# Delta-rule attention ahead of a two-stage MoE on one core: norms of six chunks on TensorE, an earlier start of chunk 0, filler products, and two substitutions with alternating operations

## The chip, the cores and the metric

The kernel runs on one core of a Trainium2 chip. The metric is the device time of the whole program in microseconds. Engines are named as in the profile: PE (TensorE), DVE (VectorE), ACT (ScalarE), POOL (GpSimd) and SP, which issues the DMAs.

## The reference

Three parts run one after the other: a delta-rule attention, a routed MoE and a gated MLP. Only the first is touched by the change.

```python
batch, n_heads, seq, head_dim = (4, 8, 768, 48)
k_n = k / (np.linalg.norm(k, axis=-1, keepdims=True) + 1e-06)
for t in range(S):
    y[:, :, t] = einsum('bhd,bhde->bhe', q_t, state)
    v_old = einsum('bhde,bhd->bhe', state, k_n_t)
    state = state + beta_t * einsum('bhd,bhe->bhde', k_n_t, v_t - v_old)
```

The 24 blocks of 128 rows that this gives (3072 tokens of 384 channels) then go through routing, eight experts and the gated MLP.

## The kernel before, in words

All of it stands in the function `attention`, whose lines are those of the profile below number 680. The 768 positions are cut into 12 chunks of 64 (c = 0 to 11), and the 32 heads of the batch lie as 16 pairs u, two heads on the two halves of the partitions. Within a chunk the recurrence is a triangular system, whose inverse is built for two chunks together, a pair j = c // 2:

- **gram** (PE, L570): 16 products of 64 x 128 for half of a chunk's heads (g = 2c + a), keys against keys and queries. **gram_out** (DVE, L464) multiplies the result by a mask MB from POOL (L263) into QA. The mask needs the inverse norms of the keys: squares on ACT (L330), sums on DVE (L444), root on ACT (L335), and four short operations on DVE, `scales` (L449 to L452).
- **steps** (DVE, L475 to L485): a transpose of QA into W, then 30 steps of a forward substitution, each a product (L481) and a sum (L483) that depends on it, and the next step depends on both. **finish** (DVE): W transposed into P (L497) and then into T (L500).
- **z_part** (PE, L579) needs T of the pair, **x_part** (PE, L588) needs P. Between and behind them stand the products of the chunk itself: value part (L624), state part (L634), query part (L645), P times R (L658), the state's update (L668), the output (L676), with copies out of PSUM by ACT between them, and transposes and logits for the routing (L596, L602). A chunk needs the state that the chunk before it leaves.

Each engine runs its list in the order in which the Python loops write it. DVE interleaves a pair's substitution with gram_out, sums and scales of later chunks by the function `advance`, which takes operations from the generator `steps` until an estimated time is used up. `s_quiet` is a counter by which DVE tells POOL when a long operation begins, and POOL's `window()` waits for it. SP loads keys of six chunks ahead (kq, 1 MB a chunk in two transfers), keys by token (ktok) and values (vt), 0.39 MB each; loads of later chunks wait for signs of progress.

Semaphores that the text speaks of: s_inv (T written), s_q (count of gram_out), s_nrm (roots done).

Of the kernel before, what the change touches and what calls it, by code (L numbers as in the profile page):

```python
# [17 lines left out]
C = 64  # L18
# [5 lines left out]
EARLY = 8  # L24
DM = H * D
# [19 lines left out]
def attention(nc, kq_d, ktok_d, vtok_d, beta_d, wroute_d, x_d, logits):  # L45

    with ExitStack() as ctx:
# [12 lines left out]
        W = sb("W", [128, BLK, BLK])  # L60
        tmp = sb("tmp", [128, 256])
        MB = sb("MB", [128, 2, NP, C])
        sq = sb("ksq", [128, 4, NP, D])
# [7 lines left out]
        minus = sb("minus", [128, 128])  # L71
        mup = sb("mup", [128, C])
# [21 lines left out]
        s_zero = sem("s_zero")  # L94
        s_zp = sem("s_zp")
        s_sq = sem("s_sq")
        s_red = sem("s_red")
# [69 lines left out]

        @block.sync
        def _(sp):
# [19 lines left out]
            for c in range(2):  # L189
                load_kt(c)  # L190
            sp.dma_start(beta[:], beta_d).then_inc(s_beta, 16)
            for c in range(2):
                for part in range(2):
                    load_kq(c, part)
            for c in range(2):
                load_kt(c + 2)
            for c in range(2):
# [4 lines left out]
            sp.dma_start(wr[:], wroute_d).then_inc(s_wr, 16)  # L202
            sp.wait_ge(s_q, 4)
            for part in range(2):
                load_kq(3, part)
            for c in range(4, 6):
                load_kt(c)
            sp.wait_ge(s_win, 1)
# [4 lines left out]
            for c in range(6, KTRING):  # L213
                load_kt(c)
# [20 lines left out]
        def _(pool):  # L235
            nc.gpsimd.memset(mup[:], 1.0)
# [49 lines left out]
            for c in range(2):  # L286
                values(c)
                keys(c)
            for c in range(2, 4):
                window()  # L290
                for a in range(2):
                    mask(c, a)
# [30 lines left out]
        def _(act):  # L323
            def squares(j):
                for i in range(2):
                    c = 2 * j + i
                    act.wait_ge(s_kt[c % KTRING], 16 * (c // KTRING + 1))
                    if j >= 2:
                        act.wait_ge(s_red, c - 3)
                    nc.scalar.activation(sq[:, c % 4], ktok[:, c % KTRING], ACT.Square).then_inc(s_sq, 1)  # L330

            def root(j):
                cols = slice(2 * j * NP, 2 * j * NP + 2 * NP)
                act.wait_ge(s_red, 2 * j + 2)
                nc.scalar.activation(nrm[:, cols], n2[:, cols], ACT.Sqrt).then_inc(s_nrm, 1)  # L335
# [8 lines left out]
            def first_block(c):  # L344
                act.wait_ge(s_inv, c // 2 + 1)
# [17 lines left out]

            def turn(h):
# [9 lines left out]
            squares(0)  # L374
            root(0)
            squares(1)
            diagonal(0)
            diagonal(1)
            root(1)
            squares(2)  # L380
            squares(3)
            first_block(0)
            z_out(0)
            diagonal(2)
            diagonal(3)
            root(2)
            for c in range(NC):
                act.wait_ge(s_rf, c + 1)
                for p in range(2):
                    nc.scalar.copy(R[:, :, p], pieces(pY[:, p, 0:DM])).then_inc(s_r, 1)  # L390
# [3 lines left out]
                if c // 2 + 3 < NC // 2:  # L394
                    if c % 2:
                        root(c // 2 + 3)
                    elif c:
# [14 lines left out]
                for a in range(2):  # L412
                    h = 2 * c + a
                    if h >= 4:
                        act.wait_ge(s_st[h % 4], h // 4 * 16)
                    nc.scalar.copy(xs[:, h % 4].rearrange("p (two x) -> p two x", two=2),
                                   pY[:, :, a * 4 * D:a * 4 * D + 4 * D]).then_inc(s_y, 1)
                if c + 1 < NC:
# [10 lines left out]
        def _(dve):  # L429
            n = [0]  # L430

            def link(ins):
                n[0] += 1
                ins.then_inc(s_chain, 1)
                dve.wait_ge(s_chain, n[0])

            v = nc.vector

            def sums(j, signal=False):
                for c in (2 * j, 2 * j + 1):  # L440
                    dve.wait_ge(s_sq, c + 1)
                    if signal and c == 2 * j:
                        dve.sem_inc(s_quiet, 1)
                    v.reduce_sum(n2[:, c * NP:c * NP + NP], sq[:, c % 4], AX.X).then_inc(s_red, 1)  # L444

            def scales(j):
                cols = slice(2 * j * NP, 2 * j * NP + 2 * NP)
                dve.wait_ge(s_nrm, j + 1)
                link(v.tensor_scalar(nrm[:, cols], nrm[:, cols], EPS, None, ALU.add))  # L449
                link(v.reciprocal(rr[:, cols], nrm[:, cols]))  # L450
                link(v.tensor_tensor(nbb[:, cols], mbeta[:, cols], rr[:, cols], ALU.mult))
                link(v.tensor_tensor(nbb[:, cols], nbb[:, cols], rr[:, cols], ALU.mult))  # L452
                dve.sem_inc(s_sc, 1)
# [13 lines left out]
            def steps(j, signal=False):  # L467
                c = 2 * j
                s = c % KRING
                dve.wait_ge(s_dq, c + 2)  # L470
                if j:
                    dve.wait_ge(s_inv, j)
                if signal:
                    dve.sem_inc(s_quiet, 1)
                v.transpose(W[:], QA[:, s:s + 2, :, 0, 0:BLK].rearrange("p s u i -> p i (s u)")).then_inc(s_win, 1)  # L475
                dve.wait_ge(s_win, j + 1)
                yield 2.0
                for i in range(1, BLK - 1):
                    w = BLK - 1 - i
                    t = tmp[:, 0:i * w].rearrange("p (w k) -> p w k", k=i)  # L480
                    link(v.tensor_tensor(t, W[:, i + 1:BLK, i:i + 1].broadcast_to([128, w, i]),  # L481
                                         W[:, i:i + 1, 0:i].broadcast_to([128, w, i]), ALU.mult))
                    link(v.tensor_tensor(W[:, i + 1:BLK, 0:i], W[:, i + 1:BLK, 0:i], t, ALU.add))  # L483
                    yield 0.32 + 0.0022 * i * w
# [993 lines left out]
```

## Time and profile before

| | us |
|---|---|
| three runs, median (lowest, highest) | 973.02 (969.2, 978.98) |
| the profiled execution, its time | 973.0 |
| the profiled execution, its span | 971.1 |
| attention, from the start to the routing's first operation | 291.0 |
| mean granted clock of PE over the span | 0.911 |

The span is from the first to the last instruction of one execution. PEclk is the granted clock of PE: 1.00 is 2.4 GHz, 0.50 is 1.2 GHz. Busy times of PE stand with it, since a product takes about twice as long at the lower level. A row of the timeline has start, length, engine, line, operation, what it writes and reads, how many were merged, and in brackets the idle time before it with what ended it ("issue" is a wait for nothing that the profile shows).

### The profile page before, as it was taken

The page shows a single profiled execution, that of the slowest core. Times are in us where ns is not written, and L with a number is a line of the kernel's source. Part 1 is how long each engine was busy: PE and PEld are TensorE (multiplying, and loading weights), DVE is VectorE, ACT ScalarE, POOL GpSimd, SP SyncE. Part 2 cuts the span into 40 slices and gives each one's busy share as a digit, 9 for nine tenths or more (in the row PEclk, how much of TensorE's full clock was granted, in tenths as well). Part 3 has the DMA queues.
Part 4 walks back from the last instruction along what each step waited for, and adds up shares of the span by engine and source line. Part 5 has one row for each costly group of instructions (what it writes and reads, how often), then busy time and mean ns, then how long its engine had stood idle before and what let it go on. Part 6 is the DMA issues. An engine that isn't in the chain of part 4 may idle for free. (4 is left out here: it accounts for less than half of the span.)

```text
span 971.1 us, 22712 instructions
## 1 busy us (share of the span) xinstructions
PE 836.7 (86%) x9706; PEld 749.8 (77%) x9706; DVE 472.5 (49%) x876; ACT 353.9 (36%) x620; POOL 127.8 (13%) x148
## 2 busy tenths in 40 slices
PE   4077899899992499999739999999999999999996
PEld 3066778788872499999728898888888888888885
DVE  5978979997008256666525543223223223233222
ACT  3134455554531245555344532422322232132111
POOL 5111231322000223424300000000000000000000
PEclk9579779997865699999959999999999999999999
DMA  8304222211103596666520002002002001001001
GB/s 292 151 28 141 83 86 84 70 54 35 36 18 131 205 363 233 212 221 225 179 98 1 1 1 65 1 1 66 1 1 65 0 0 32 0 0 32 1 1 33
DMA packets 23152, 78.78 MB, mean 81 GB/s; under 512 B 3456, under 2 KB 12800, under 8 KB 20384
## 3 DMA queue, kind: packets, MB, share of 16 engines
q1 hardware_dynamic: 20064, 63.04, 19.6%
q0 software_dynamic: 2432, 7.47, 2.3%
q10 hardware_dynamic: 576, 7.08, 1.8%
q8 instruction: 65, 1.06, 0.4%
q14 instruction: 15, 0.12, 0.0%
HBM read 64.99 MB, written 12.58 MB: 80 GB/s over the span
## 5 line engine op out<-in xcount | busy, mean ns | idle before, releaser
L1387 PE MATMUL pg<-xT,wg 128*128 128x512 f32 x648 | 164.7, 397 | 1.7 <-DVE xT L1319 1.7
L1371 PE MATMUL po<-wo,hh 128*128 128x384 f32 x864 | 163.7, 337 | 0.1
L1329 DVE TENSOR_TENSOR hf<-pv,sil 128x512 f32<-128x512 f32 x72 | 49.8, 691 | 226.8 <-PE pv L1387 200.9
L1387 PE MATMUL pv<-xT,wv 128*128 128x512 f32 x648 | 158.7, 389 | 0.0
L1371 PEld LDWEIGHTS po<-wo,hh 128*128 128x128 f32 x864 | 153.2, 188 | 5.6 <-DVE hh L1331 0.4
L1387 PEld LDWEIGHTS pv<-xT,wv 128*128 128x128 f32 x648 | 121.7, 188 | 26.1
L1387 PEld LDWEIGHTS pg<-xT,wg 128*128 128x128 f32 x648 | 121.1, 190 | 26.3 <-DVE xT L1319 3.0
L1280 ACT CAST hh<-hf 128x512 fp32r<-128x512 f32 x72 | 44.7, 621 | 151.4 <-DVE hf L1329 151.4
L1276 ACT ACTIVATE sil<-pg 128x512 f32<-128x512 f32 x72 | 43.2, 600 | 151.1 <-PE pg L1387 151.1
L1331 DVE TENSOR_TENSOR hh<-hf,hh 128x512 fp32r<-128x512 f32 x72 | 49.8, 692 | 49.4 <-ACT hh L1280 49.4
L1123 PE MATMUL ph<-xh,w1h 128*128 128x256 f32 x576 | 71.8, 285 | 2.1 <-DVE xh L1075 2.1
L1123 PEld LDWEIGHTS ph<-xh,w1h 128*128 128x128 f32 x576 | 71.3, 192 | 2.5 <-issue 2.5
L1136 PE MATMUL py<-w2h,eh 128*128 128x384 f32 x384 | 68.6, 336 | 2.7 <-DVE w2h L1067 2.7
L1136 PEld LDWEIGHTS py<-w2h,eh 128*128 128x128 f32 x384 | 66.2, 188 | 2.9 <-issue 2.9
L481 DVE TENSOR_TENSOR tmp<-W 128x30 f32<-128x30 f32 (+9 forms) x180 | 62.2, 346 | 6.0 <-DVE nbb L452 0.3
L483 DVE TENSOR_TENSOR W<-W,tmp 128x30 f32<-128x30 f32 (+9 forms) x180 | 60.5, 336 | 6.2
L579 PE MATMUL pzx<-T,QA 32*32 32x32 f32 x768 | 17.1, 201 | 38.2 <-DVE T L500 31.7
L570 PE MATMUL pB<-kq 64*64 64x128 f32 x640 | 29.3, 328 | 21.7 <-DMA kq<-in_kq 13.9
L579 PEld LDWEIGHTS pzx<-T,QA 32*32 32x32 f32 x768 | 15.2, 116 | 39.6 <-DVE T L500 32.1
L263 POOL TENSOR_TENSOR MB<-mup,nbb 128x512 f32<-128x512 f32 x24 | 24.7, 1042 | 127.9 <-DVEq L462 56.2
L570 PEld LDWEIGHTS pB<-kq 64*64 64x64 f32 x640 | 23.2, 164 | 23.3 <-issue 19.4
L1082 DVE SCALAR_TENSOR_TENSOR eh<-ph,eh 128x512 fp32r<-128x512 f32 x32 | 21.9, 687 | 32.0 <-ACT eh L1035 32.0
(191 smaller groups left out, 1026.8 us busy)
## 6 DMA issues: line engine op xcount, KB each, us to landing
w1s<-in_w SPq DMA_DIRECT2D x9, 1536.0 KB, 6.9
w2s<-in_w SPq DMA_DIRECT2D x9, 1536.0 KB, 6.4
kq<-in_kq SPq DMA_DIRECT2D x12, 512.0 KB, 6.5
ktok<-in_ktok SPq DMA_DIRECT2D x12, 384.0 KB, 5.3
vt<-in_vtok SPq DMA_DIRECT2D x12, 384.0 KB, 3.2
kq<-in_kq SPq DMA_DIRECT2D x24, 192.0 KB, 3.3
x<-xs SPq DMA_DIRECT2D x24, 192.0 KB, 2.1
xt<-x SPq DMA_DIRECT2D x6, 768.0 KB, 4.8
```

The lines of the kernel that those rows point to most:

```text
L481: link(v.tensor_tensor(t, W[:, i + 1:BLK, i:i + 1].broadcast_to([128, w, i]), W[:, i:i + 1, 0:i].broadcast_to([128, w, i]), ALU.mult))
L483: link(v.tensor_tensor(W[:, i + 1:BLK, 0:i], W[:, i + 1:BLK, 0:i], t, ALU.add))
L570: ins = nc.tensor.matmul(bank[tokens(u, e), parity(u), u % 4 * 2 * C:u % 4 * 2 * C + 2 * C], kq[half(e), s, u, 0:C], kq[half(e), s, u], st ...
L579: ins = nc.tensor.matmul(pzx[high(t), u * BLK:u * BLK + BLK], QA[low(t), c % KRING, u, 0, BLK:C], T[low(t), c % 2 * NP + u], start=True, s ...
L1123: ins = nc.tensor.matmul(ph[f][:, j * UNIT:(j + 1) * UNIT], w1h[a][:, w], xh[b][x][:, k], start=(k == 0 and n == 0), stop=(k == KD - 1 and ...
L1136: ins = nc.tensor.matmul(py[j][:, 0:DM], hh[a][:, k, m], w2h[w][:, k * DM:(k + 1) * DM], start=(k == 0 and n == 0), stop=(k == K1 - 1 and ...
L1276: nc.scalar.activation(sil[:], pg[f % 2][:], ACT.Silu).then_inc(s_sil, 1)
L1280: nc.scalar.copy(hh2[f % 2][0][:], hf[:]).then_inc(s_hhi, 1)
L1329: v.tensor_tensor(hf[:], pv[f % 2][:], sil[:], ALU.mult).then_inc(s_hf, 1)
L1331: v.tensor_tensor(hh2[f % 2][1][:], hf[:], hh2[f % 2][0][:].bitcast(F32), ALU.subtract).then_inc(s_hlo, 1)
L1371: ins = nc.tensor.matmul(po[j][:, 0:DM], a[:, j * 128:(j + 1) * 128], w[:, f, :], start=(f == 0 and n == 0), stop=(f == K2 - 1 and n == 2))
L1387: ins = nc.tensor.matmul(ps[:], a[:, k, c], x[:, k, :], start=(k == 0 and n == 0), stop=(k == KD - 1 and n == 2))
```

## The change

Seven edits, all in `attention`:

1. **Norms of chunks 0 to 5** no longer come from ktok. ACT squares the keys as they lie in kq (128 x 1024 for a chunk), PE sums over the channels by 32 products with a column of ones (`norm`), and ACT takes the root out of PSUM. ACT's squares and DVE's sums of chunks 0 to 5 go; chunks 6 to 11 keep them.
2. **Loads**: SP no longer waits for progress in the first loads, and all six kq chunks are issued ahead of wr and of all ktok and vt but two of each.
3. **T before P** in `finish`; `first_block` and `x_part` wait for P by a semaphore of its own, s_pt.
4. **Chunk 0 early**: its value, state and query part and ACT's copy of R come ahead of z_part(0), and the gram_outs of chunks 2 and 3 are put between the steps of pair 0.
5. **Two buffers** W and tmp; pair 1's substitution begins in the last third of pair 0's, and `advance(first, 1000.0, work)` takes one operation of each in turn. Pair 0's early steps alternate in the same way with the scales of chunks 4 and 5.
6. **Fillers**: products of a 128 x 128 tile of ones with a 128 x 384 tile of ones into pX, read by nobody: 4 at the start, 16 ahead of z_part(0), and 3 at the end of each odd chunk ahead of z_part of the next, at five places.
7. POOL's masks, values and keys are put in the order that goes with it.

```diff
-            sp.wait_ge(s_q, 1)
-            for part in range(2):
-                load_kq(2, part)
...
+            for c in range(4):
                 for part in range(2):
                     load_kq(c, part)
             for c in range(2):
                 load_vt(c)
                 load_kt(c)
             for c in range(4, KRING):
                 for part in range(2):
                     load_kq(c, part)
+            sp.dma_start(wr[:], wroute_d).then_inc(s_wr, 16)
+            for c in range(2, KTRING):
+                load_kt(c)
...
+            def key_squares(c):
+                act.wait_ge(s_kq[c], 32)
+                if c >= 2:
+                    act.wait_ge(s_nf, c - 1)
+                nc.scalar.activation(by_channel(c), kq[:, c, :, 0:C], ACT.Square).then_inc(s_nk, 1)
...
-                v.transpose(P[:, s:s + 2, :, BLK:C].rearrange("p s u i -> p i (s u)"), W[:])
+                v.transpose(T[:].rearrange("p u k -> p k u"), X[:].rearrange("p i k -> p k i")).then_inc(s_inv, 1)
                 if signal:
                     dve.sem_inc(s_quiet, 1)
-                v.transpose(T[:].rearrange("p u k -> p k u"), W[:].rearrange("p i k -> p k i")).then_inc(s_inv, 1)
+                v.transpose(P[:, s:s + 2, :, BLK:C].rearrange("p s u i -> p i (s u)"), X[:]).then_inc(s_pt, 1)
...
+            def warm_up(count):
+                for i in range(count):
+                    nc.tensor.matmul(pX[:, 0:DM], dense[:, 0:128], dense[:], start=True, stop=True)
+
+            def norm(c):
+                pe.wait_ge(s_nk, c + 1)
+                for u in order:
+                    for e in range(2):
+                        o = DM + c * 8 + place(u).start // D
+                        ins = nc.tensor.matmul(pS[tokens(u, e), parity(u), o:o + 1], by_channel(c)[half(e), u],
+                                               dense[half(e), 0:1], start=True, stop=True)
+                ins.then_inc(s_nf, 1)
...
+            value_part(0)
+            state_part(0)
+            query_part(0)
+            warm_up(WARM_FIRST)
+            z_part(0)
...
+                if c % 2 and c + 1 < NC:
+                    pe.wait_ge(s_xe, 2 * c)
+                    warm_up(WARM_PAIR)
                 if c + 1 < NC:
                     z_part(c + 1)
```

DVE's start, before:

```order
L510 MEMSET pS 128x512 x2
L513 TENSOR_SCALAR mbeta<-beta 128x192
L444 TENSOR_REDUCE n<-ksq 128x16 x2
L449 TENSOR_SCALAR nrm<-nrm 128x32
L450 RECIPROCAL rr<-nrm 128x32
L451 TENSOR_TENSOR nbb<-mbeta,rr 128x32
L452 TENSOR_TENSOR nbb<-nbb,rr 128x32
L464 TENSOR_TENSOR QA<-pB,MB 128x1024
```

DVE from the end of pair 0's first steps on, with the change (L512 is gram_out, L524 the transpose into W, L532 and L536 the two operations of a step; those of pair 1 are the small ones):

```order
L512 TENSOR_TENSOR QA<-pY,MB 128x1024
L532 TENSOR_TENSOR tmp<-W 128x240
...
L536 TENSOR_TENSOR W<-W,tmp 128x13x18
L524 STREAM_TRANSPOSE W<-QA 128x1024
L532 TENSOR_TENSOR tmp<-W 128x228
L532 TENSOR_TENSOR tmp<-W 128x30
L536 TENSOR_TENSOR W<-W,tmp 128x12x19
L536 TENSOR_TENSOR W<-W,tmp 128x30
L532 TENSOR_TENSOR tmp<-W 128x220
L532 TENSOR_TENSOR tmp<-W 128x58
```

The sums of the first pairs are gone, the gram_outs of chunks 2 and 3 stand inside pair 0, and 24 operations of pair 1 stand between the last 24 of pair 0, ahead of T.

PE's start with the change (L638 filler, L631 gram, L645 norm, L656, L667 and L675 value, state and query part, L685 z_part):

```order
L645 MATMUL pS<-dense,ksq 64x1 x64
L631 MATMUL pY<-kq 64x128 x16
...
L631 MATMUL pB<-kq 64x128 x16
L656 MATMUL pY<-vt,minus 128x384 x2
L667 MATMUL pY<-St,kq 64x48 x32
L675 MATMUL pY<-St,kq 64x48 x32
L638 MATMUL pX<-dense 128x384 x16
L685 MATMUL pzx<-T,QA 32x32 x32
L695 MATMUL pzx<-P,Zs 32x32 x32
L631 MATMUL pB<-kq 64x128 x16
```

All nine grams and three parts of chunk 0, with 16 fillers behind them, now stand ahead of the first z_part; before, three grams and these parts stood behind it.

## Rows read from the trace of the kernel before

**Rows 1.** Busy time by engine (windows), attention from pair 1's T on.
```profile
core 0: us, PE busy (x) PEld busy (x) DVE busy (x) ACT busy (x) POOL busy (x), PEclk, DMA share, GB/s
99.00:291.00 192.00, 177.40 (x5108) 153.53 (x5108) 124.25 (x281) 94.61 (x204) 37.62 (x31) 0.82 0.19 59
```

**Rows 2.** Timeline: T of pair 0, z_parts of chunks 0, 1, 2, 8, 9, the end of attention.
```profile
47.45 1.98 DVE L500 STREAM_TRANSPOSE T<-W 128x1024 f32<-128x1024 f32 x1
49.48 1.92 PE L579 MATMUL pzx<-T,QA 32*32 32x32 f32 x64 [25.84 <-DVE T L500]
...
75.08 1.20 PE L579 MATMUL pzx<-T,QA 32*32 32x32 f32 x64
...
98.98 1.92 PE L579 MATMUL pzx<-T,QA 32*32 32x32 f32 x64 [5.84 <-DVE T L500]
...
212.04 0.66 PE L579 MATMUL pzx<-T,QA 32*32 32x32 f32 x29
...
227.14 1.20 PE L579 MATMUL pzx<-T,QA 32*32 32x32 f32 x64
...
290.97 0.35 DVE L811 TENSOR_REDUCE mx<-logits 128x24 f32<-128x192 f32 x1 [52.05 <-PEq L47]
```

**Rows 3.** Timeline: the first load, ACT's square, DVE through pair 0 and sums.
```profile
3.75 0.84 ACT L330 ACTIVATE ksq<-ktok 128x768 f32<-128x768 f32 x1 [0.33 <-DMA ktok<-in_ktok]
10.63 1.98 PE L570 MATMUL pB<-kq 64*64 64x128 f32 x32 [10.63 <-DMA kq<-in_kq]
22.22 0.18 DVE L449 TENSOR_SCALAR nrm<-nrm 128x32 f32<-128x32 f32 x1
23.39 0.21 DVE L481 TENSOR_TENSOR tmp<-W 128x30 f32<-128x30 f32 x1 [0.15 <-DVE nbb L452]
...
32.62 0.41 DVE L481 TENSOR_TENSOR tmp<-W 128x238 f32<-128x238 f32 x1
...
45.40 0.09 DVE L485 MEMSET W<- 128x32 f32 x1
...
55.77 1.80 DVE L444 TENSOR_REDUCE n<-ksq 128x16 f32<-128x768 f32 x2
```

**Rows 4.** Windows: what the DMAs moved (last column GB/s), at the start.
```profile
0.00:10.60 10.60, 0.00 (x0) 0.00 (x0) 3.96 (x9) 3.40 (x5) 4.66 (x14) 1.00 0.79 262
22.00:34.00 12.00, 1.64 (x40) 1.40 (x32) 10.71 (x35) 1.73 (x3) 0.00 (x0) 0.64 0.98 376
```

**Rows 5.** Timeline, DVE: a gram_out, independent neighbours, dependent neighbours.
```profile
85.60 1.22 DVE L464 TENSOR_TENSOR QA<-pB,MB 128x1024 f32<-128x1024 f32 x1
...
296.71 0.17 DVE L832 COPY cum<-tot 128x8 f32<-128x8 f32 x1
296.79 0.34 DVE L833 TENSOR_TENSOR cum<-tot 128x184 f32<-128x184 f32 x1
...
299.10 0.17 DVE L808 CAST ints<-pad 128x8 int32<-128x8 f32 x1
299.30 0.17 DVE L809 TENSOR_SCALAR ints<-ints 128x8 int32<-128x8 int32 x1
```

**Rows 6.** Timeline, PE: 128x384 products at either clock, one wait for gram_out.
```profile
79.01 1.56 PE L624 MATMUL pY<-vt,minus 128*128 128x384 f32 x4
...
104.04 2.91 PE L624 MATMUL pY<-vt,minus 128*128 128x384 f32 x4
...
189.53 0.67 PE L658 MATMUL pB<-R,P 64*64 64x48 f32 x16 [1.01 <-DVE QA L464]
```

**Rows 7.** Windows: stretches at the lower clock (PEclk is the third column from the right).
```profile
94.90:108.20 13.30, 9.22 (x156) 7.14 (x158) 12.09 (x23) 2.55 (x5) 6.40 (x5) 0.50 0.08 30
142.80:149.20 6.40, 6.40 (x80) 4.38 (x74) 5.24 (x14) 1.99 (x5) 1.04 (x1) 0.50 0.01 3
231.60:248.20 16.60, 16.45 (x365) 15.06 (x368) 6.68 (x14) 4.52 (x11) 5.77 (x4) 0.50 0.01 2
265.70:285.60 19.90, 19.75 (x358) 16.92 (x354) 0.00 (x0) 6.54 (x14) 0.00 (x0) 0.50 0.01 2
```

More of the change, by code:

```diff
@@ L235, in _ @@
         def _(pool):
+            nc.gpsimd.memset(dense[:], 1.0).then_inc(s_dense, 1)
             nc.gpsimd.memset(mup[:], 1.0)
@@ L285, in _ @@
                     mask(c, a)
[L286 to L289, printed above, removed]
+            for a in range(2):
+                mask(2, a)
+            for a in range(2):
                 window()
-                for a in range(2):
-                    mask(c, a)
+                mask(3, a)
+            window()
+            values(0)
+            window()
+            keys(0)
+            window()
+            values(1)
+            window()
+            keys(1)
+            window()
             for a in range(2):
@@ L362, in x_out, with residual @@
                 ins.then_inc(s_p, 1)
+            def residual(c):
+                act.wait_ge(s_rf, c + 1)
+                for p in range(2):
+                    nc.scalar.copy(R[:, :, p], pieces(pY[:, p, 0:DM])).then_inc(s_r, 1)
             def turn(h):
@@ L417, in _ @@
                                    pY[:, :, a * 4 * D:a * 4 * D + 4 * D]).then_inc(s_y, 1)
+                if not c:
+                    root(3)
                 if c + 1 < NC:
@@ L518, in _ @@
                     gram_out(c, a)
-            sums(1)
+            scales(1)
             work = steps(0)
+            advance(work, 7.0, scale_ops(2))
+            for a in range(2):
+                gram_out(2, a, True)
+            advance(work, 4.0)
+            for a in range(2):
+                gram_out(3, a, True)
+            advance(work, 3.0)
+            first, work = work, steps(1, True)
             advance(work, 1.0)
-            scales(1)
-            advance(work, 1000.0)
+            advance(first, 1000.0, work)
             finish(0, True)
-            for c in range(2, 4):
-                for a in range(2):
-                    gram_out(c, a)
-            sums(2)
-            work = steps(1)
-            advance(work, 1.0)
-            scales(2)
-            advance(work, 1.0)
             gram_out(4, 0)
@@ L549, in _ @@
                     finish(c // 2 + 1, True)
+                if not c:
+                    gram_out(5, 1)
                 if c + 4 < NC:
@@ L604, in logit @@
                 ins.then_inc(s_lf, 1)
+            pe.wait_ge(s_dense, 1)
+            warm_up(WARM_START)
             pe.wait_ge(s_zero, 1)
             pe.wait_ge(s_const, 5)
-            for g in range(6):
+            gram(0)
+            norm(0)
+            norm(1)
+            gram(1)
+            norm(2)
+            gram(2)
+            norm(3)
+            for g in range(3, 6):
                 gram(g)
-            z_part(0)
+            norm(4)
+            norm(5)
             for g in range(6, 9):
                 gram(g)
+            value_part(0)
[3 more added lines that the diff above has]
+            z_part(0)
             pe.wait_ge(s_wr, 16)
@@ L640, in _ @@
                     turn(2 * c - 2)
-                pe.wait_ge(s_r, 2 * c + 2)
-                for u in order:
-                    for e in range(2):
-                        ins = nc.tensor.matmul(pY[half(e), parity(u), place(u)], kq[half(e), sk, u, C:2 * C],
-                                               own(St, half(e), u), start=(u in (0, 4)), stop=False,
-                                               skip_group_check=True)
-                ins.then_inc(s_y1, 1)
+                if c:
+                    query_part(c)
                 if c:
```

196 lines of the change are left out of this document (122 added, 74 removed).

## The prediction, made before the changed kernel was run

> **What bounds the kernel now.** Read the windows by stage first, then the timeline of PE, then what its waits name. In the attention from pair 1's T to the routing (99 to 291 us), PE is busy 177.4 of 192.0 us at a mean clock of 0.82, DVE 124.3 [rows 1]. So PE's own list sets the end there. Ahead of it DVE does: PE sits idle for 25.84 us before z_part(0) starts at 49.48 and for 5.84 us before z_part(2) at 98.98, both until a T of DVE [rows 2]. The later z_parts shown have no such bracket [rows 2], so DVE delivers in time, without much to spare. Two things can therefore shorten the attention: z_part(2) earlier, and PE's list of chunks 2 to 11 shorter, which is a question of the clock. Stretches at 1.2 GHz are 13.3, 6.4, 16.6 and 19.9 us long [rows 7], and two more look like the 6.4 us one. A chunk without any took 227.14 - 212.04 = 15.1 us [rows 2]. What follows the attention is the same code, and I carry it over unchanged.
>
> **When pair 0's steps begin.** The scales of chunks 4 and 5 are now taken in turn with the first steps, and DVE waits for their root there. That root needs all six kq chunks in SBUF. Queued up to the last are 7.96 MB (beta 0.10, six kq of 1.05, four of 0.39). By 10.6 us 262 x 10.6 = 2.78 MB had moved, and in a full queue 376 GB/s [rows 4]: 10.6 + 5.18/0.376 = 24.4 us. Transfers overlap, though: when the first kq had landed at 10.63 [rows 3], 1.92 MB were queued up to it and 2.78 had moved. The same excess gives 26.7; I take 25.5. A square of 1024 columns is 0.84 x 1024/768 = 1.1 [rows 3], a norm (64 tiny products in the trace) is bounded by a z_part, 1.20 at the upper clock and 1.92 at the lower [rows 2], and the root takes half a microsecond. Steps begin at **28.5** (27 to 31) instead of 23.39 [rows 3]. The masks of chunks 0 and 1 also come later, since the first root now waits for two kq, but that ends before 28.5. The sums that DVE loses (0.9 each [rows 3]) are covered by this wait and are worth nothing at the start.
>
> **T of pair 0.** From the first step to the end of T: 60 operations of pair 0, 22.0 (23.39 to 45.40 [rows 3]); 24 of pair 1, 9.2 (23.39 to 32.62 [rows 3]); four gram_outs of chunks 2 and 3 of 1.15 (1.22 [rows 5] less some overlap), 4.6; two transposes of 1.98 [rows 2], 4.0; four operations of scales, 1.2 (22.22 to 23.39 [rows 3]); memset 0.2. Against it the alternation. In the trace an independent neighbour starts 0.08 us after a 0.17 us operation, a dependent one 0.20 us after it [rows 5], so 0.12 us per operation. Over 48 alternated steps and some 8 with scales that is 6.7. Total 34.5, so T is done at **63.0**, 13.6 later than before. T now comes ahead of P, a transpose of the same size, so the 2 us of P no longer stand in front of it.
>
> On the alternation the Trainium skill, page "VectorE: DVE Perf Modes", section "The DRAIN you can't avoid", speaks against the change: the next operation does not start until the pipeline is empty, with or without semaphores. The rows disagree with it (0.08 against 0.20), and I go by them; by that rule the saving would be 0.
>
> **z_part(0) and the 16 fillers.** values(0) on POOL starts with gram_out(3,0): 28.5, 18 step operations and the scales 6.7, two gram_outs, ten operations 4.3, so about 42, and 1.5 for itself. The value part is 1.5 or 2.9 us [rows 6], the state part about a z_part, 1.2 or 1.9 [rows 2], the query part up to twice that, and ACT's copy between them 0.9: about 6 us at the upper and 9.5 at the lower clock. A 128x384 product is two records, 0.37 us each at the upper and 0.71 at the lower clock (1.56 and 2.91 for four [rows 6]). So 16 fillers cost 11.9 or 22.7 us. They end at 61.4 if PE is warm throughout and at 76 if it never gets warm. I take a warm-up on the way: z_part(0) at **65**. The four at the start and the six norms run while PE had been idle.
>
> **Chunks 0 and 1.** A chunk without a cold stretch took 15.1 us from z_part to z_part [rows 2]. Chunk 0 has value, state and query part already behind it, 4.6 at that clock, so 10.5 are left (before it was 75.08 - 49.48 = 25.6, with three grams and waits in it): z_part(1) at 75.5. The gram of chunk 4's second half comes behind z and x, near 69.7, and DVE has both gram_outs of chunk 4 in a row, so it idles some 3.7 us for it. Then DVE: gram_out 1.15, 36 operations of pair 1, 12.8 (32.62 to 45.40 [rows 3]), two sums 1.8, gram_out, scales, T 2.0. T of pair 1 is done at **90**, 9 earlier. Chunk 1 took 98.98 - 5.84 - 75.08 = 18.1 us of PE before, 15.1 would be warm [rows 2]; I take 16.6, and 2.2 for three fillers. **z_part(2) at 94.3**, PE arriving after DVE, 4.7 us earlier than before.
>
> **Chunks 2 to 11.** Before: 290.97 - 98.98 = 192.0 us. (a) No idle wait for T ahead of z_part(2), so the clock need not fall as at 94.9. The stretch reached to 108.2 [rows 7], 9.2 us of work at half speed: -4.6. (b) Four more groups of three fillers, 2.2 each at the upper clock: +8.8 (17.2 at the lower). (c) A stretch of 6.5 us (190.6 to 197.1, like the 6.4 us row) lies behind a 1.01 us wait for a gram_out [rows 6]. DVE is further ahead now: -1.0 and -3.3. (d) The stretch at 142.8 [rows 7] begins right behind z_part(4), where a filler now stands: -3.2. (e) The two longest stretches, 16.6 and 19.9 us [rows 7], lie among chunks 9 to 11. All six average 11.5; if these two shrank to that, PE would gain 6.7, and I count half, 3.4. Sum 192.0 - 4.6 + 8.8 - 4.3 - 3.2 - 3.4 = 185.3. DVE went from T of pair 1 to T of pair 4 within the 113.1 us from z_part(2) to z_part(8) (98.98 to 212.04 [rows 2]), so that T comes at 203 or sooner. PE's z_part(8) by the terms above: 94.3 + 113.1 + 6.6 - 12.1 = 201.9. The two are level, and DVE may cap a larger gain.
>
> End of attention 94.3 + 185.3 = 279.6 instead of 291.0: **-11.4 us**. The profiled execution had 973.0 with a span of 971.1, and the median of the runs is the same 973.0, so the forecast is **961.6**.
>
> **The rivals.** What counts is how much of the cold time goes, so the cases are ordered by that. About 1% (9.7 us) is what a measurement of this kernel can tell from no change.
> - *Fillers hold the clock nearly everywhere.* z_part(2) at 92.8, then 192.0 - 4.6 + 8.8 - 1.0 less half of 55.8 us of stretches (27.9) = 167.3: end at 260, **942**. For it: after the dense stretch at 104.04 the clock rose within 4 us [rows 6, 7]. Against it: the two long stretches were not ended by a dense value part in them. Chance 0.17.
> - *The lead is used up by the fillers.* z_part(2) at 95.7, the stretches only move elsewhere: 95.7 + 192.0 - 4.6 + 8.8 = 291.9, **974**; with (c) and (d) alone 966. For it: PE is busy throughout the long cold stretches (16.45 of 16.60 [rows 7]), so idle time is not what keeps the clock low. Chance 0.25.
> - *Alternating saves nothing*, as the rule above says. T of pair 0 at 69.7, z_part(0) 4 us later than forecast, and the rest with it: **966**. The rows speak against it. Chance 0.06.
> - *Slower: the fillers themselves run at 1.2 GHz.* The 16 end at 76 rather than 65 (+11), and the later groups cost 4.3 instead of 2.2 (+2.1 five times), with (a), (c), (d), (e) as forecast: 961.6 + 11 + 10.5 = **983**. It decides from the point where the 16 end later than about 76. For it: PE is nearly idle from 20 to 42 us. Chance 0.10.
> - The forecast: 0.42, results from 955 to 966.
>
> **Numbers.** Likeliest 961.6. The range leaves out most of the first case's lower part and of the slower one: 946 to 975. The ends of the load time (27 to 31) move it by 2 us, inside that. Faster by over 1% (below 963.3): 0.17 + 0.8 x 0.42 + a little = 0.53. Slower by over 1% (above 982.7): 0.07. Within: 0.40.
>
> **What the changed profile would show.** First step of pair 0 near 28.5, held by the root of chunks 4 and 5; alternated operations starting about 0.28 us after a 0.40 us one; T of pair 0 before P, done near 63; the 16 fillers ending at 61 to 67 with PEclk 1.00 in most; T of pair 1 near 90 and z_part(2) behind it without an idle bracket for DVE; fewer than 60 us at 0.50 between there and the end. The forecast is wrong if z_part(2) still waits for T, if the fillers' records last 0.71, or if the cold total is the same as before.

## The result, and the profile after

| | before | changed |
|---|---|---|
| time, median of 20 runs each | 972.83 us (968.33 to 982.68) | 967.42 us (956.88 to 976.18) |
| ratio, 95% interval | | 0.9932 [0.9906, 0.9958] |
| span of the profiled execution | 971.1 us | 972.3 us (time 974.22) |
| its mean granted clock | | 0.913 |
| end of the attention in it | 290.97 [rows 2] | 291.34 |

The change made the kernel 0.7% faster, by an interval that does not reach 1. The ratio is one of the undisturbed runs alone, and the profiled execution of the changed kernel is one of its long ones, so its span says nothing against the ratio. Its runs go by their mean clock: 974 to 976 us at 0.912 to 0.915, 961.6 to 962.3 at 0.928 to 0.935, 956.9 at 0.936.

The attention ends in this trace at 291.34, no earlier than before. In all fourteen traces of this case the rest of the program, from there to its end, took 681.1 to 685.5 us, so what sets these executions apart lies in the attention. The median execution of the changed kernel has no trace; by these numbers its attention would have ended at 282 to 286 us (an estimate).

The start of the attention, timeline of the changed kernel (columns as in the rows of the kernel before; x2 is one operation of each pair, merged):

```profile
29.32 0.18 DVE L485 TENSOR_SCALAR nrm<-nrm 128x32 f32<-128x32 f32 x1 [1.88 <-ACT nrm L351]
...
49.80 0.51 DVE L532 TENSOR_TENSOR tmp<-W 128x228 f32<-128x228 f32 x2
50.23 0.52 DVE L536 TENSOR_TENSOR W<-W,tmp 128x228 f32<-128x228 f32 x2
50.66 0.52 DVE L532 TENSOR_TENSOR tmp<-W 128x220 f32<-128x220 f32 x2
...
52.48 10.59 PE L638 MATMUL pX<-dense 128*128 128x384 f32 x32
...
60.85 2.12 DVE L553 STREAM_TRANSPOSE T<-W 128x1024 f32<-128x1024 f32 x1
62.85 1.92 DVE L556 STREAM_TRANSPOSE P<-W 128x1024 f32<-128x1024 f32 x1
63.02 1.20 PE L685 MATMUL pzx<-T,QA 32*32 32x32 f32 x64
```

T of pair 0 is done at 62.97, P behind it, and z_part(0) starts 0.05 us after T, at 63.02, where it started at 49.48 before [rows 2]. The 16 fillers end at 63.07 with T: PE waits for nothing there. From here to z_part(2):

```profile
69.27 1.22 DVE L512 TENSOR_TENSOR QA<-pB,MB 128x1024 f32<-128x1024 f32 x1 [3.45 <-issue]
70.64 3.65 PE L759 MATMUL pB<-R,P 64*64 64x48 f32 x64 [1.54 <-DVE QA L512]
78.12 1.93 PE L685 MATMUL pzx<-T,QA 32*32 32x32 f32 x64
...
85.75 1.22 DVE L512 TENSOR_TENSOR QA<-pB,MB 128x1024 f32<-128x1024 f32 x1
87.12 1.10 PE L631 MATMUL pB<-kq 64*64 64x128 f32 x32 [0.92 <-DVE QA L512]
88.26 2.11 DVE L553 STREAM_TRANSPOSE T<-W 128x1024 f32<-128x1024 f32 x1 [0.36 <-DVE nbb L494]
92.00 1.22 DVE L512 TENSOR_TENSOR QA<-pB,MB 128x1024 f32<-128x1024 f32 x1
93.36 3.65 PE L759 MATMUL pB<-R,P 64*64 64x48 f32 x64 [1.90 <-DVE QA L512]
...
100.58 2.20 PE L638 MATMUL pX<-dense 128*128 128x384 f32 x6
102.71 1.20 PE L685 MATMUL pzx<-T,QA 32*32 32x32 f32 x64
```

T of pair 1 is done at 90.37, 8.6 us earlier than before (z_part(2) started on it at 98.98), but z_part(2) starts at 102.71, 3.7 us later than the 98.98 of [rows 2]. What holds PE now is not T but the two gram_outs of chunk 5 (brackets 0.92 and 1.90), which stand on DVE behind all steps of pair 1 (the first) and behind its P (the second); and 24 of these 40 us are at the lower clock. Busy time by stage (us; busy us and instructions of PE, PE's weight loads, DVE, ACT, POOL; granted clock; DMA share; GB/s):

```profile
49.00:66.00 17.00, 14.70 (x225) 9.91 (x219) 16.65 (x53) 2.56 (x5) 3.69 (x4) 1.00 0.17 48
66.00:83.00 17.00, 14.80 (x369) 13.45 (x362) 12.87 (x30) 8.36 (x17) 1.04 (x1) 0.50 0.23 72
93.00:100.00 7.00, 6.64 (x167) 6.25 (x171) 4.67 (x12) 3.46 (x8) 1.47 (x1) 0.52 0.24 66
102.70:291.30 188.60, 173.52 (x5133) 146.94 (x5132) 118.30 (x269) 94.35 (x203) 36.30 (x28) 0.90 0.20 61
158.00:165.00 7.00, 7.00 (x98) 4.99 (x91) 6.17 (x16) 2.44 (x5) 2.00 (x2) 0.51 0.01 2
196.00:209.00 13.00, 13.00 (x250) 10.53 (x245) 7.34 (x24) 4.83 (x11) 1.04 (x1) 0.50 0.17 48
237.00:254.00 17.00, 16.85 (x358) 14.68 (x357) 4.59 (x7) 5.02 (x13) 5.77 (x4) 0.51 0.01 3
256.90:289.80 32.90, 29.81 (x965) 26.02 (x964) 0.00 (x0) 17.74 (x41) 0.00 (x0) 1.00 0.10 33
```

Warm while the 16 fillers run and 3 us behind them, then 17 us at 1.2 GHz (clock 0.50) in chunk 0, again for 7 us in chunk 1, and later three stretches of 7, 13 and 17 us, 37 us in all. The last 33 us are warm, where before one of the long cold stretches lay [rows 7].

### The profile page after: what moved, and what is told of

It reads as the page before. It is cut to its first block and busy times, and to the rows that moved or that the text cites. A ratio compares the mean times of both kernels' runs of the same rounds, so it can differ in the third digit from the quotient of the medians.

```text
span 972.3 us, 23616 instructions
## 1 busy us (share of the span) xinstructions
PE 867.7 (89%) x10160; PEld 768.2 (79%) x10160; DVE 459.7 (47%) x870; ACT 354.9 (37%) x623; POOL 128.8 (13%) x149
## 5 line engine op out<-in xcount | busy, mean ns | idle before, releaser
L532 DVE TENSOR_TENSOR tmp<-W 128x234 f32<-128x234 f32 (+13 forms) x180 | 60.1, 339 | 5.0
L536 DVE TENSOR_TENSOR W<-W,tmp 128x234 f32<-128x234 f32 (+13 forms) x180 | 58.5, 331 | 5.2
L631 PE MATMUL pB<-kq 64*64 64x128 f32 x640 | 29.9, 339 | 13.8 <-DVE QA L512 12.0
L1121 ACT CAST w2h<-w2s 128x1536 fp32r<-128x1536 f32 x16 | 23.6, 1473 | 36.3 <-PE py L1240 25.9
L631 PEld LDWEIGHTS pB<-kq 64*64 64x64 f32 x640 | 24.0, 171 | 15.6 <-issue 15.2
L1165 DVE TENSOR_TENSOR w1h<-w1s,w1h 128x1536 fp32r<-128x1536 f32 x16 | 27.4, 1755 | 18.0 <-ACT w1h L1115 18.0
## 6 DMA issues: line engine op xcount, KB each, us to landing
kq<-in_kq SPq DMA_DIRECT2D x24, 192.0 KB, 3.2
x<-xs SPq DMA_DIRECT2D x24, 192.0 KB, 2.4
```

The source lines that it names most:

```text
L532: mark = link(v.tensor_tensor(t, X[:, i + 1:BLK, i:i + 1].broadcast_to([128, w, i]), X[:, i:i + 1, 0:i].broadcast_to([128, w, i]), ALU.mult))
L536: mark = link(v.tensor_tensor(X[:, i + 1:BLK, 0:i], X[:, i + 1:BLK, 0:i], t, ALU.add))
L631: ins = nc.tensor.matmul(bank[tokens(u, e), parity(u), u % 4 * 2 * C:u % 4 * 2 * C + 2 * C], kq[half(e), s, u, 0:C], kq[half(e), s, u], st ...
L1165: ins = v.tensor_tensor(w1h[1][:, c], w1s[:, c], w1h[0][:, c].bitcast(F32), ALU.subtract)
```

## The experiments

Three theories stood for the gain. **Lead**: T of pair 1 is ready earlier, so PE's list starts earlier at chunk 2. **Clock**: the fillers keep PE at 2.4 GHz for longer. **Alternation**: independent neighbours on DVE pay for the longer start. Against the clock theory stood the rival of the prediction that the cold stretches only move. Times are medians; every ratio is to the kernel before on the same chip, and ratios are what is compared between groups of runs, since the kernel before had 976.87, 976.36 and 978.75 us beside the three groups. Each kernel is the changed one with the edit shown, if nothing else is said.

A check of the clock theory needs no new kernel: PE's busy time. From z_part(2) to the end of the attention PE was busy 177.40 of 192.0 us before [rows 1] and 173.52 of 188.60 with the change, of which four groups of fillers are 8.8. Its idle time is 15 us in both; its own products take 12.7 us less. The number of its own products is the same, so what is shorter is each of them, not the waits between them.

### The whole change, measured a second time

> The changed kernel as it is, for a second trace of it beside the runs below. Its first trace had z_part(2) at 102.7 us, PE cold (1.2 GHz) for about 25 us of chunks 0 and 1 and for 37 us behind them. If the time of this kernel follows where the clock falls, this run's span and mean clock lie on one line with the twenty known (974 us at 0.913, 962 us at 0.935), and what differs between the two traces is the place and number of the cold stretches, while T of pair 0 (63.0) and T of pair 1 (90.4) stay within 1 us. If the time is set by DVE instead, these T move with the span.

Measured: 965.31 us, 0.9895 [0.9849, 0.994]. The two measurements agree within their intervals; the gain lies at 0.7 to 1.05%. This trace is of an execution of 975.88 us, with the attention's end at 290.97. It differs in chunk 0:

```profile
66.00:71.50 5.50, 3.96 (x157) 3.71 (x149) 3.23 (x7) 3.78 (x7) 1.05 (x1) 0.98 0.01 3
71.50:80.50 9.00, 8.07 (x230) 7.13 (x228) 8.45 (x20) 4.82 (x10) 0.00 (x0) 0.50 0.46 135
...
75.57 1.38 PE L685 MATMUL pzx<-T,QA 32*32 32x32 f32 x43
...
92.30 3.65 PE L759 MATMUL pB<-R,P 64*64 64x48 f32 x64 [1.91 <-DVE QA L512]
```

The clock falls at 71.5 instead of 66 and z_part(1) starts at 75.57, 2.6 us sooner. Yet z_part(2) comes at 101.47, only 1.2 us sooner, since PE waits for the gram_outs of chunk 5 here too, 1.61 and 1.91 us. Behind it the cold time is again about 37 us, in four stretches at other places (from 120, 162, 201 and 243), and T of pair 0 and 1 are done at 63.20 and 89.29.

### Fillers off: all, the later ones, the first ones

```diff
-WARM_START, WARM_FIRST, WARM_PAIR = 4, 16, 3
+WARM_START, WARM_FIRST, WARM_PAIR = 0, 0, 0
```

> All three groups of fillers left out (4 at the start, 16 ahead of z_part(0), 3 at five places); the results of the kernel do not depend on them. Theory A (fillers pay by the clock): PE's list is 5 x 2.2 = 11 us shorter, but chunks 0 to 11 lose more than that at 1.2 GHz, so the time is that of the kernel before or above (971 to 980). Theory B (fillers only cost, since PE is busy in its cold stretches anyway): the time falls by up to 11 us to 956 to 960 and the cold total behind z_part(2) stays near 37 us. z_part(0) must start cold here and chunk 0 must take some 4 us more than with the 16.

The next kernel has 4, 16, 0 there, the third one 4, 0, 3. The wait that stands ahead of each later group stays.

> Only the groups of 3 at the end of odd chunks left out. Theory A: cold stretches appear right behind the z_part of even chunks, and the time rises to 970 or more. Theory B: 11 us shorter less what DVE then makes PE wait, 956 to 962.

> Only the 16 fillers ahead of z_part(0) left out. They ran while PE waited for T of pair 0 and ended with it, so they cost nothing. Theory A: chunk 0 starts at 1.2 GHz and z_part(1) comes 3 to 5 us later, the time rises by as much. Theory B: the clock falls within chunk 0 anyway (it fell at 66 us in the first trace, 3 us behind the last filler), so no change beyond 2 us.

| fillers | time | ratio | z_part(0), (1), (2) |
|---|---|---|---|
| 4, 16, 3 (repeat) | 965.31 | 0.9895 [0.9849, 0.994] | 63.25, 75.57, 101.47 |
| 0, 0, 0 | 979.06 | 1.0 [0.9943, 1.0056] | 67.41, 83.5, 106.06 |
| 4, 16, 0 | 979.21 | 1.003 [0.9985, 1.0074] | 64.59, 78.92, 102.36 |
| 4, 0, 3 | 973.76 | 0.9985 [0.9946, 1.0023] | 63.8, 79.87, 103.0 |

The restructured start by itself is worth nothing, and neither group of fillers alone gives a gain that can be measured; both together give 1%. Chunks 2 to 11 in the windows of these kernels, columns as above; first the repeat:

```profile
103.00:290.00 187.00, 171.70 (x5063) 144.43 (x5055) 118.45 (x269) 94.00 (x202) 36.39 (x28) 0.90 0.20 61
```

Without fillers, its start and the same stretch:

```profile
58.00:89.00 31.00, 18.08 (x451) 16.31 (x452) 25.49 (x68) 10.05 (x19) 4.52 (x4) 0.50 0.15 44
...
103.00:290.00 187.00, 168.52 (x5207) 143.12 (x5209) 120.13 (x276) 94.35 (x201) 36.25 (x28) 0.87 0.21 65
```

Without the later groups (4, 16, 0):

```profile
103.00:290.00 187.00, 169.80 (x5065) 144.75 (x5062) 118.74 (x269) 92.82 (x197) 36.24 (x28) 0.85 0.20 61
```

With the later groups and without the 16 (4, 0, 3), and then the kernel before:

```profile
103.00:290.00 187.00, 172.28 (x5060) 144.81 (x5061) 118.31 (x269) 91.47 (x194) 36.33 (x28) 0.88 0.20 60
...
103.00:290.00 187.00, 172.94 (x5010) 149.56 (x5010) 120.56 (x272) 92.37 (x199) 36.05 (x28) 0.83 0.19 60
```

Without fillers PE is cold for 31 us from 58 on; with them for 17 us (9 in the repeat). Behind chunk 1 the clock is 0.90 and 0.88 with the later groups, 0.87 and 0.85 without them, 0.83 before. These are single executions, and their means move from one to the next, so the ratios carry the verdict and the rows only say where the time lies.

### The kernel before with nothing but fillers

28 fillers ahead of z_part(0), where PE sat idle [rows 2], and 3 in each odd chunk with the wait ahead of them; nothing else of the change:

```diff
+WARM_FIRST, WARM_PAIR = 28, 3
...
+            warm_up(WARM_FIRST)
             z_part(0)
...
+                if c % 2 and c + 1 < NC:
+                    pe.wait_ge(s_xe, 2 * c)
+                    warm_up(WARM_PAIR)
```

> The kernel before with fillers alone: 28 products ahead of z_part(0), where PE is idle for 25.8 us, and 3 at the end of each odd chunk. Theory A1 (the fillers' gain stands by itself, the restructured start is worth nothing: without any filler it had measured 1.00 of before): the time falls by 8 to 14 us, 963 to 969, like the whole change. Theory A2 (fillers need the restructured start, since z_part(2) here waits 5.8 us for T of pair 1 and lets the clock fall whatever stands in front): 970 to 975, and a cold stretch behind z_part(2) remains as at 94.9.

Measured: 966.08 us (961.13 to 967.84), 0.9889 [0.9835, 0.9943], as much as the whole change. Its timeline, and then its chunks 2 to 11:

```profile
23.86 19.22 PE L611 MATMUL pX<-dense 128*128 128x384 f32 x56
...
49.31 0.91 PE L582 MATMUL pzx<-T,QA 32*32 32x32 f32 x26 [6.23 <-DVE T L503]
...
99.70 1.49 PE L582 MATMUL pzx<-T,QA 32*32 32x32 f32 x48 [4.80 <-DVE T L503]
```

```profile
99.70:282.60 182.90, 171.51 (x5132) 145.21 (x5132) 124.35 (x280) 94.44 (x203) 37.64 (x30) 0.91 0.21 62
```

z_part(2) still waits 4.80 us for T, so there is no lead at all here, and z_part(2) is 0.7 us later than before. The attention still ends at 282.64, 8.3 us earlier: chunks 2 to 11 took 182.9 us instead of 192.0, at 0.91 instead of 0.82. PE's busy time fell from 177.40 to 171.51 us although 8.8 us of fillers were added, and its idle time only from 14.6 to 11.4. The mean clock of its six runs is 0.930 to 0.940, that of the eleven of the kernel before beside them 0.898 to 0.918. The lead is not needed for the gain. What this kernel has in common with the changed one is the fillers and products that run at the upper clock for longer.

### The alternation alone

The links of the chain on DVE wait at once, so that a pair of alternated operations no longer overlaps:

```diff
-                return n[0]
+                dve.wait_ge(s_chain, n[0])
...
-                dve.wait_ge(s_chain, mark)
+                pass
```

> The changed kernel with DVE's order kept, each operation waiting for the one in front of it, and nothing else: one wait an operation. The run before it had that wait and a second, already fulfilled one, which alone spaced operations 0.07 us wider in all six pairs. My step: T of pair 0 near 68 to 69 (5 to 6 us later than 63), T of pair 1 near 95, time 3 to 6 us above the changed kernel (968 to 972). If waiting is free: T of pair 0 at 63.

Measured: 978.66 us, 0.9983 [0.994, 1.0026]. The same operations as in the rows of the changed kernel above:

```profile
51.27 0.63 DVE L532 TENSOR_TENSOR tmp<-W 128x228 f32<-128x228 f32 x2
51.94 0.64 DVE L536 TENSOR_TENSOR W<-W,tmp 128x228 f32<-128x228 f32 x2
```

Two operations (one of each pair) every 0.67 us instead of every 0.43, that is 0.12 us per operation, and T of pair 0 at 70.31 instead of 62.97, T of pair 1 at 99.06 instead of 90.37. z_part(2) comes at 112.58, 9.9 us later, and the attention ends at 297.57 instead of 291.34. Against 0.9932 and 0.9895 that is 0.5 to 0.9% of the kernel, 5 to 9 us, about all of what the change gains; its interval overlaps that of the first measurement and touches that of the repeat, so the ratios alone do not show the size; the traces, with the attention's end 6.2 us later, support it. The alternation does not bring the gain, but it pays for the start that was moved.

A first form of this experiment left the marks in place and added the wait to them:

```diff
+                dve.wait_ge(s_chain, n[0])
```

> The changed kernel with the same order on DVE, but every operation of the substitutions waits for the one right in front of it, as before, so that the alternation hides nothing. My step (0.12 us for each of 56 operations): T of pair 0 at 68 to 70 instead of 63, z_part(0) with it, T of pair 1 at 95 to 96, and the time 3 to 6 us up. The rule that a next operation waits for an empty pipeline anyway: T of pair 0 stays at 63 and the time stays.

Measured: 992.79 us, 1.0171 [1.0111, 1.0231]. It changed more than it should: every operation, also those of the later pairs, now has two waits, and the second is always fulfilled.

```profile
50.58 0.41 DVE L533 TENSOR_TENSOR tmp<-W 128x238 f32<-128x238 f32 x1
51.09 0.41 DVE L537 TENSOR_TENSOR W<-W,tmp 128x238 f32<-128x238 f32 x1
```

The changed kernel, same size, each operation waiting once for the one in front of it:

```profile
71.27 0.41 DVE L532 TENSOR_TENSOR tmp<-W 128x238 f32<-128x238 f32 x1
71.71 0.41 DVE L536 TENSOR_TENSOR W<-W,tmp 128x238 f32<-128x238 f32 x1
```

Starts are 0.51 us apart instead of 0.44, so one more wait on DVE costs 0.07 us per operation even when nothing is waited for. It prices a wait, and says nothing on the alternation.

### Fillers in every chunk

```diff
-                if c % 2 and c + 1 < NC:
+                if c and c + 1 < NC:
```

> Fillers of 3 at the end of every chunk from 1 on (5 more groups, 11 us of PE at the upper clock). If the clock falls right behind the stores at a chunk's end whatever its parity, as at 158, 196 and 237 in the first trace (behind the z_parts of chunks 5, 7 and 9), the five stretches behind odd z_parts go (37 us at half speed, 18 us back), and the time falls by 5 or more. If the places are only moved, it rises by 5 to 11.

Measured: 965.83 us, 0.9889 [0.9827, 0.9951]. The clock behind chunk 1:

```profile
103.00:278.00 175.00, 165.63 (x5154) 137.78 (x5153) 118.34 (x269) 94.15 (x201) 36.35 (x28) 1.00 0.21 66
```

No cold stretch for 175 us, and the attention ends at 280.55. Five more groups cost 5 x 2.2 = 11 us of PE. The 37 us at half speed were worth up to 18.5 us, so at most 7.5 was left, where 5 or more had been expected. In the median of the runs nothing beyond the change itself can be seen.

### DVE's order in chunk 0

Eight operations of pair 1 come ahead of gram_out(4,1), so DVE has work while PE computes that gram, and the gram_outs of chunk 5 come sooner:

```diff
+                if not c:
+                    advance(work, 3.0)
...
-                advance(work, SHARE[0] if c else 3.0)
+                if c:
+                    advance(work, SHARE[0])
```

> Only DVE's order changed: 8 operations of pair 1 go ahead of the second gram_out of chunk 4, for which DVE idled 3.45 us. That gram_out stays where PE needs it, everything of DVE behind it comes 3.5 us earlier, so PE no longer waits 0.92 and 1.90 us for the gram_outs of chunk 5 in chunk 1. If these waits are what ate the lead of T of pair 1 (my theory), z_part(2) comes 3 us or more earlier and the cold stretch at 93 to 100 goes: 959 to 963. If PE's clock in chunk 0 (cold 66 to 83) is what ate it, the waits go but z_part(2) moves by less than 3 us and the time by less than 2.

Measured: 962.44 us (959.8 to 968.85), 0.9877 [0.982, 0.9935]. PE in chunk 1, timeline and windows:

```profile
86.23 1.07 PE L634 MATMUL pB<-kq 64*64 64x128 f32 x32
...
90.47 2.07 PE L762 MATMUL pB<-R,P 64*64 64x48 f32 x64
```

```profile
63.00:83.00 20.00, 16.38 (x451) 14.75 (x451) 18.63 (x43) 10.06 (x19) 2.90 (x4) 0.58 0.20 62
83.00:101.00 18.00, 17.28 (x541) 14.43 (x540) 11.64 (x20) 8.79 (x19) 6.55 (x6) 1.00 0.40 114
...
103.00:270.00 167.00, 154.45 (x4926) 130.59 (x4921) 115.61 (x264) 88.95 (x190) 35.28 (x27) 0.96 0.21 65
```

z_part(1) is where it was (78.11). Both brackets of chunk 5's gram_outs are gone, 2.8 us, the cold stretch from 93 to 100 is gone with them (P times R of chunk 1 takes 2.07 us instead of 3.65), and z_part(2) starts at 97.14, 5.6 us earlier. That shows what had held it. The interval overlaps that of the change as it is, so it isn't shown that the whole kernel gains by it.

### The cold chunk 0, and small groups everywhere

Three kernels go on from the last one. The first puts two fillers into each of the two gaps of chunk 0:

```diff
             z_part(0)
+            warm_up(2)
...
+                if not c:
+                    warm_up(2)
```

> The reordered gram_out as in the last call, and four more fillers in chunk 0, where PE is idle anyway: two between z_part(0) and x_part(0) (idle 1.31 us), two behind the gram that P times R waits for (idle 1.54 us). If idle time right behind the 16 fillers is what let the clock fall at 66 us: PEclk stays 1.00 there, z_part(1) comes at 73 to 75 instead of 78.1, and the time falls by 3 to 5 us to 957 to 960. If it falls whatever is done: z_part(1) at 78 or later and the time stays at 962.

The second adds to it one filler for every chunk from 1 on in place of three for each odd one, the third two.

```diff
-WARM_START, WARM_FIRST, WARM_PAIR = 4, 16, 3
+WARM_START, WARM_FIRST, WARM_PAIR = 4, 16, 2
...
-                if c % 2 and c + 1 < NC:
+                if c and c + 1 < NC:
```

> As the run above, but one filler at the end of every chunk from 1 on (10 in all, 7.3 us) instead of three at every second (15, 11 us). Three at every chunk had held 1.00 from 103 to 278 us. If one is enough for that: time 4 us less than with three at odd chunks, 953 to 957. If not: cold stretches return behind z_parts and the time is 962 or more.

> As the run above with two fillers at the end of every chunk from 1 on (20 in all, 14.7 us). If two hold the clock as three did: 7 us less than three at every chunk, so 955 to 959. If two are too few, 962 or more; if the stretches were few with three at odd chunks already, 3 to 4 us more than that.

| | time | ratio |
|---|---|---|
| gaps filled | 968.26 (956.68 to 974.32) | 0.9916 [0.9875, 0.9958] |
| and one in each chunk | 965.63 (957.7 to 976.6) | 0.9847 [0.978, 0.9915] |
| and two in each chunk | 957.83 (954.74 to 967.4) | 0.9835 [0.978, 0.9891] |

Chunk 0 with the gaps filled:

```profile
63.00:83.00 20.00, 15.45 (x461) 11.92 (x460) 18.90 (x40) 10.06 (x19) 3.94 (x4) 0.91 0.20 62
```

The same kernel, three fillers in each odd chunk, from chunk 2 on; then the one with one filler in each:

```profile
103.00:270.00 167.00, 153.32 (x5007) 129.84 (x5006) 116.97 (x268) 90.12 (x193) 35.26 (x27) 0.99 0.22 65
...
103.00:280.00 177.00, 165.09 (x4802) 136.84 (x4802) 116.81 (x266) 87.47 (x185) 35.20 (x27) 0.87 0.21 62
```

Two in each, from chunk 2 on:

```profile
103.00:270.00 167.00, 156.61 (x4948) 131.17 (x4939) 114.99 (x262) 91.83 (x198) 35.31 (x27) 1.00 0.22 68
```

The fillers in the gaps keep 63 to 83 us at 0.91 instead of 0.58, and chunk 0 takes 12.0 us instead of 15.1, with 12.4 in each of the other two kernels. The repeat of the change had 12.3 without them, though. That kernel's ratio is no better than without them (0.9916 against 0.9877), and its runs spread over 18 us. Its trace shows the lead lost again at once: z_part(2) starts at 99.20, 2.1 us later than in the kernel that it goes on from, after a z_part(0) 1.4 us later (64.41), 1.83 us idle inside z_part(1) that the profile puts to no wait and 1.26 us for gram_out(5,1), and the attention ends at 275.55 against 275.93.

On the number of fillers the traces and the ratios disagree. One per chunk shows 0.87, two show 1.00 over 167 us with an attention that ends at 270.47. But the first trace is of an execution of 974.82 us and the second of one of 954.74, the shortest of its six; three of the six runs with one filler took 957.7 to 959.5 us, at mean clocks of 0.933 to 0.940. The ratios, 0.9847 and 0.9835, do not differ, and three in each odd chunk show 0.99 as well in an execution of 956.68. So it isn't shown that two hold the clock where one doesn't. The last kernel has the lowest median of all, and five of its six runs lie from 954.7 to 963.8. It beats the kernel before by 1.6%, and its interval ends at 0.9891, below the 0.9906 at which that of the change begins in its first measurement, though it overlaps that of the repeat and that of the reordered kernel.

## Why the prediction was right, and where it was not

The time was forecast as 961.6 us in 946 to 975; measured were 967.42 and 965.31. The sign and the range held; the first median lies just above the 955 to 966 that went with the forecast, the second inside. The forecast sum was -11.4 us; the two measurements give -0.68% and -1.05%, some -6.6 and -10.2 us. That the time came so near is in part luck, and no trace bears the sum out: two steps missed by 8.4 and 3.3 us, and the attention, forecast to end at 279.6, ended at 291.34 and 290.97 in the two traced executions. Step by step:

| step | forecast | measured |
|---|---|---|
| first steps, held by the root of chunks 4 and 5 | 28.5 | 29.32, behind ACT's nrm |
| T of pair 0, ahead of P | 63.0 | 62.97 |
| alternation, saved per operation | 0.12 | 0.12 |
| 16 fillers | 11.9 if warm | 10.59, warm |
| z_part(0) | 65 | 63.02 |
| z_part(1) | 75.5 | 78.12 (75.57 in the repeat) |
| T of pair 1 | 90 | 90.37 (89.29 in the repeat) |
| DVE's wait for gram_out(4,1) | 3.7 | 3.45 |
| z_part(2) | 94.3 | 102.71 (101.47 in the repeat) |
| chunks 2 to 11 | 185.3 | 188.6 (189.5 in the repeat) |
| groups of three fillers | 2.2 each | 2.20 each |
| cold time behind z_part(2) | under 60 | 37 in both |

**What held.** DVE's chain came out well, because each term had a row of its own [rows 2, 3, 5]. That T of pair 0 fits to a tenth of a microsecond is luck: the steps began 0.8 us late (29.32 for 28.5), and from there to T it took 33.65 us instead of 34.5. The 0.12 us that independent neighbours save is the difference between the changed kernel and the one without the alternation. The Trainium skill, page "VectorE: DVE Perf Modes", section "The DRAIN you can't avoid", has it that the next operation doesn't start before the pipeline has drained, with or without semaphores. The same section adds that a next operation that is not held starts earlier, which the prediction left out when it set the section against the change. By the first sentence alone T of pair 0 would have come near 69.7. It came at 62.97, and at 70.31 only where each operation waited for the one before; the runs here disagree with the first sentence taken alone and agree with the addition.

**The step that failed: chunks 0 and 1.** z_part(2) was forecast at 94.3, "PE arriving after DVE", and came at 102.71 and 101.47. The larger part is a wait that was put at nothing. The prediction saw that DVE stands idle for gram_out(4,1) but did not follow the same queue one chunk further, to gram_out(5,0) behind all steps of pair 1 and gram_out(5,1) behind its P, for which PE waits 0.92 and 1.90 us. P times R of chunk 1 starts only behind the second, at 93.36 (92.30 in the repeat). From there to z_part(2) it took 6.67 us with PE at the upper clock throughout (90.47 to 97.14 in the reordered kernel). With the clock held, z_part(2) would so have come at 100.0 (99.0 in the repeat), still 4.7 to 5.7 us after the forecast; the forecast's own T at 90, with P and a gram_out behind it, gives 99.8. These are estimates from the rows. The kernel with eight operations moved ahead shows it: both waits gone and z_part(2) at 97.14.

The smaller part, 2.7 us here and 2.5 in the repeat, is the clock in that last stretch, at 1.2 GHz from 93 to 100. Chunk 1 with its fillers was priced at 18.8 us and took 24.6 and 25.9. Chunk 0, too, was priced at the upper clock all through: 10.5 us, where it took 15.1 with the clock falling at 66, 12.3 in the repeat with the clock falling at 71.5, and 12.0 with its gaps filled. But chunk 0 did not decide z_part(2): 2.6 us won there in the repeat brought 1.2. Together the two turn "4.7 us earlier" into 3.7 later, and the lead of T, 8.6 us, was worth nothing. It is a term of this prediction that had the wrong sign.

**Chunks 2 to 11: the right mechanism, a little too large.** Without the four groups of fillers (8.8 us), the stretch took 179.8 us instead of 192.0: 12.2 us won, where terms (a), (c), (d) and (e) came to 15.5. Cold time there fell from six stretches of 11.5 on average, 69 us, to 37. But it is not term by term as forecast: there are still stretches of 13 and 17 us with PE busy throughout (13.00 of 13.00, 16.85 of 17.00), and the repeat has them at other places. Their number fell rather than their length. These traces are of executions of 974.22 and 975.88 us; how long the stretch was in one near the median isn't known.

**DVE as a cap.** The forecast had T of pair 4 and z_part(8) level near 202. T comes at 212.15 and z_part(8) at 218.86, both late, T 6.7 ahead. DVE spent its lead waiting for PE's grams (5.77 us for the gram_out at 105.23, 3.61 for the one at 208.89, right ahead of this T); so the later T's are no evidence that DVE bounds.

**The rivals.** That the fillers hold the clock nearly everywhere (942) is what the last kernel reaches behind chunk 1 in its trace, and not the change in either of its two; its attention ends at 270.47, not at 260, with z_part(2) at 96.27 instead of 92.8 and more fillers, 18 instead of 12 from chunk 2 on, at 0.73 us each. That the lead is used up (966 or 974) came true in its first half, z_part(2) late, not in its second, since the cold time did shrink; the time of 967.42 is nearer to the 966 of this case than to the forecast. Of the slower case, fillers at 1.2 GHz, there is no sign: 10.59 us for 16. That the alternation saves nothing is refuted by the rows above.

**What stays open.** Why the clock falls at 66 with PE busy for 14.8 of the next 17 us, why it falls elsewhere in the next execution of the same kernel, and why both groups of fillers are needed for a gain. What a run's mean clock is set by also stays open: one kernel's executions spread over 20 us, and its time goes with that mean. At an equal mean clock the change is not faster than the kernel before in the groups beside the experiments (at 0.918, 972.0 and 973.9 against 969.3; at 0.923, 967.6 and 967.8 against 966.1), which fits a gain by the clock alone.

## What to carry to other kernels

An engine that gets its input earlier gains only if what stands behind it in the same queue also comes earlier: follow the queue of the engine that was moved for one stage more than the change touches, to each consumer that waits on it. Where PE is busy and yet a third of the time at the lower clock, try a few dense products without a reader before restructuring anything; on the old order they brought as much as the whole change. How many are enough is not settled here: one or two in each chunk and three in every second or every chunk all gained 0.7 to 1.7%, with intervals that mostly overlap. And look at which execution a trace is of before comparing clocks: with one kernel's executions 20 us apart, one trace each doesn't rank two kernels.

## What the runs showed of the hardware

- A few 128x384 products of a tile of ones among small products raise the granted clock: over the whole program 0.930 to 0.940 in six runs of the kernel before with fillers, 0.898 to 0.918 in eleven without. From 103 to 270 us it was 0.86 before; with two per chunk 1.00, with three in every chunk 1.00, with three in every second chunk 0.89 and 0.89, on the reordered kernel 0.96, and with chunk 0's gaps filled as well 0.99, one execution each.
- The granted clock can stay at 0.50 or 0.51 with PE busy in 13.00 of 13.00 us and in 16.85 of 17.00 us. So idle time is not the only thing that keeps it low. Where it falls differs between two executions of one kernel (66 and 71.5 us).
- On DVE an operation that waits for the one right in front of it costs 0.12 us more than one that doesn't (0.67 against 0.43 us for two), and a wait that is already fulfilled 0.07 us (0.51 against 0.44).
- Run to run, one kernel on one core spread over 2% (956.88 to 976.18 us) with its mean clock from 0.936 down to 0.912.
